# Attention with two expert layers: q and k laid out as dims by tokens, and another share-out of the low parts

### What is the reference?

```python
# attention: 2 batches, 8 heads, 768 tokens, 64 dims; proj has 6 columns
q_bits = (einsum('bhsd,dk->bhsk', q, proj) > 0)        # the same for k
mask = q_bucket[:, :, :, None] == k_bucket[:, :, None, :]
scores = where(mask, scale * q @ k.T, -1e9)
scores -= max(scores)
attn = exp(scores); attn /= sum(attn) + 1e-9
x = (attn @ v) as [1536 tokens, 512]
# dense layer, d_ff 2048
h = x @ w_in
x = (h * sigmoid(h)) @ w_out
# experts: tokens with x @ w_skip > 0 go to the best of 8 experts, weighted by its gate
out[t] = x[t] + gate_w[t] * (relu(x[t] @ w1[e]) @ w2[e])
```

### What does the change do?

The host lays q and k out as (head, dim) by token, so that a pair of heads loads as 128 rows and needs no transposes; the items "T" are gone. ScalarE copies the high parts of q and k straight from the loaded rows, and GpSimd subtracts their low parts (before: VectorE, from PSUM). In pair 0 the projection is one float32 product on the loaded rows. In four steps of a pair the full exponential is written back over the scores in PSUM and VectorE subtracts there; the other eight stay GpSimd's, and in the last pair the two engines alternate. In a step of VectorE's the score bank is free only when the subtraction is done. Four maxima matmuls and the last turn move from one pair's steps into the first two steps of the next. At the beginning TensorE gets products of zeros between its own, and the constants come in other pieces; behind the last pair the first dense tile comes ahead of the last two steps' values instead of between them.

```diff
-STEP_ITEMS = [_T[0:2], _T[2:4], _J[0:2], _J[2:4], _M[0:3], _M[3:6], _M[6:9], _M[9:12],
-              _M[12:14] + _MT[0:1] + _M[14:15], _M[15:18], _M[18:21], _M[21:24]]
+STEP_ITEMS = [[], [], [], _J[0:2], _J[2:4], _M[0:3], _M[3:6], _M[6:9], _M[9:12],
+              _M[12:13] + _MT[0:1] + _M[13:14], _M[14:17], _M[17:20]]
+LEFT_ITEMS = [_M[20:23], _M[23:24] + _MT[1:2]]
+FIRST, STEADY, LAST = range(3)
+HIGH_AT = (2, 3), (0, 1)
+LOW_AT = (2, 3), (1, 2)
+VALUES_AT = 6, 3
+LOW_ON_DVE = (4, 5, 8, 9), (1, 2, 3, 4), (1, 3, 5, 7, 9, 11)
...
-        raw_q = sb("raw_q", [P, KT, 2, D], F32, am)
+        raw_q = sb("raw_q", [P, S], F32, am)
...
+            def nothing(out, start, stop):
+                pe.matmul(out, spare[:, 0:out.shape[0]], spare[:].unsqueeze(1).to_broadcast([P, HALF // P, P]),
+                          start=start, stop=stop)
             def prep(p, u, idx):
-                if kind == "T":
...
-                    for j in range(3):
-                        rows = raw[:, 3 * h + j].rearrange("p a d -> p (a d)")
-                        last = pe.transpose(bank[:, j * P:(j + 1) * P], rows, ident)
+                if kind == "J" and isinstance(p, int) and p == 0:
...
+                    last = pe.matmul(bank[:, 0:HALF], proj_f[:, "qk".index(x), :], raw[:, cols], start=True, stop=True)
...
                     for i in range(KT // 2, KT):
+                        if i > KT // 2:
+                            for _ in range(2):
+                                nothing(value_ps[0:SHIFT_ROW + 1, 1, 0:HALF], False, False)
                         last = own_shift_row(i)
...
             def scores(p, u, s, kind):
                 pe.wait_ge(exp_done, STEPS * p + s + 1)
+                if s >= 2 and s - 2 in LOW_ON_DVE[kind]:
+                    wait_low(pe, p, s - 2, kind)
...
                 if isinstance(p, int) and (p, s) == (0, 0):
+                    for _ in range(3):
+                        nothing(work_ps[:, 0, 0:HALF], True, True)
                     pe.wait_ge(own_shift, 2)
...
             def exponentials(p, s, kind):
-                act.wait_ge(probs_ready, STEPS * p + s + 1)
-                act.activation(probs[s % 2][:, :, 0:HALF], score_ps[s % 2][:, :, 0:HALF], ACT.Exp,
+                on_dve, turn = low_turn(p, s, kind)
+                if on_dve:
+                    full = score_ps[s % 2]
+                else:
+                    act.wait_ge(probs_pool, turn + 1)
+                    full = probs[LOW_ON_POOL[kind].index(s) % 2]
+                act.activation(full[:, :, 0:HALF], score_ps[s % 2][:, :, 0:HALF], ACT.Exp,
                                scale=float(D) ** -0.5).then_inc(exp_done, 1)
...
             # VectorE
             def low_exponentials(p, s):
                 dve.wait_ge(exp_done, STEPS * p + s + 3)
-                dve.tensor_tensor(probs_lo[s % RING][:], probs[s % 2][:], probs_hi[s % RING][:].bitcast(F32),
-                                  ALU.subtract).then_inc(probs_ready, 1)
+                dve.tensor_tensor(probs_lo[s % RING][:, :, 0:HALF], score_ps[s % 2][:, :, 0:HALF],
+                                  probs_hi[s % RING][:, :, 0:HALF].bitcast(F32), ALU.subtract).then_inc(probs_dve, 1)
...
             # GpSimd
+            def split_low(p, x):
+                raw, j = raw_q if x == "q" else raw_k, "qk".index(x)
+                for h in (0, 1):
+                    cols = slice(h * HALF, (h + 1) * HALF)
+                    pool.wait_ge(hi_ready, NX * p + _X.index((x, h)) + 1)
+                    pool.tensor_tensor(lo_rows[:, j, cols], raw[:, cols], hi_rows[:, j, cols].bitcast(F32),
+                                       ALU.subtract).then_inc(lo_ready, 1)
...
-            for _ in values(PAIRS - 1, 1, STEPS - 2):
-                pass
             hidden(0, 0, 0)
-            for _ in values(PAIRS - 1, 1, STEPS - 1):
-                pass
+            for s in (STEPS - 2, STEPS - 1):
+                for _ in values(PAIRS - 1, 1, s, LAST):
+                    pass
```

More of the change, by code:

```diff
@@ L70 @@
 C_N = C_SLOT + P
-_T = [("T", 0, x, h) for x in "qk" for h in (0, 1)]
+_X = [(x, h) for x in "qk" for h in (0, 1)]
 _J = [("J", 0, x, h) for x in "qk" for h in (0, 1)]
@@ L93 @@
 _FIRST = [(0, i) for i in range(AHEAD, NI)]
-_SECOND = [(1, i) for i in range(NI - 1)]
+_SECOND = [(1, i) for i in range(LEFT)]
+_CUTS = [0, 2, 4, 8, 12, 16, 19, 22, LEFT]
 FIRST_TODO = ([_FIRST[len(_FIRST) * s // _SPLIT:len(_FIRST) * (s + 1) // _SPLIT] for s in range(_SPLIT)]
-              + [_SECOND[len(_SECOND) * s // (STEPS - _SPLIT):len(_SECOND) * (s + 1) // (STEPS - _SPLIT)]
-                 for s in range(STEPS - _SPLIT)])
+              + [_SECOND[a:b] for a, b in zip(_CUTS[:-1], _CUTS[1:])])
 def item_of(p, idx):
@@ L105, in at, with low_turn @@
     return (FIRST_AT if isinstance(p, int) and p == 0 else AT)[item]
[L110 to L114, removed]
+PLACES = [(), (), (), (2, 6), (2, 6), (1, 4, 7), (1, 4, 7), (1, 4, 7), (1, 4, 7),
+          (0, 5, 8), (1, 4, 7), (1, 4, 7)]
+LEFT_PLACES = [(1, 4, 7), (0, 6)]
+NX = len(_X)
+FIRST, STEADY, LAST = range(3)
[3 more added lines that the diff above has]
+LOW_ON_DVE = (4, 5, 8, 9), (1, 2, 3, 4), (1, 3, 5, 7, 9, 11)
+LOW_ON_POOL = tuple(tuple(s for s in range(STEPS) if s not in mine) for mine in LOW_ON_DVE)
+def low_turn(p, s, kind):
+    on_dve = s in LOW_ON_DVE[kind]
+    of = LOW_ON_DVE if on_dve else LOW_ON_POOL
+    return on_dve, len(of[STEADY]) * p + of[kind].index(s)
 LAG = 2
@@ L363, in work_banks, with wait_low @@
             return banks[idx % len(banks)], len(banks)
+        def wait_low(engine, p, s, kind):
+            on_dve, turn = low_turn(p, s, kind)
+            if on_dve:
+                engine.wait_ge(probs_dve, turn + 1)
+            else:
+                engine.wait_ge(probs_pool, turn + 3)
         def part_to(queue, dst, below, part, j, a, signal):
@@ L396, in load_qk, with spread_features @@
             def load_qk(head, s=(qk_in, qk_in)):
-                for raw, rows, signal in ((raw_q, q_t, s[0]), (raw_k, k_t, s[1])):
-                    for a in (0, 1):
-                        sp.dma_start(raw[:, :, a, :], rows[:, bass.ds(head + a, 1), :].rearrange("p o (j d) -> p (o j) d", d=D)).then_inc(signal, 16)
+                for raw, rows, signal in ((raw_q, q, s[0]), (raw_k, k, s[1])):
+                    sp.dma_start(raw[:], rows[bass.ds(head * D, P), :]).then_inc(signal, 16)
             def load_v(head):
                 sp.dma_start(raw_v[:].rearrange("p (a j) d -> p a (j d)", a=2), v_t[:, bass.ds(head, 2), :]).then_inc(v_in, 16)
[L404 to L408, removed]
+            def spread_features(p, u, a):
+                sp.wait_ge(hi_ready, NX * p + 2)
+                part_to(sp, q_mask[a], 0, hi_rows, 0, a, feature_in[a])
+                sp.wait_ge(hi_ready, NX * p + NX)
+                part_to(sp, k_mask[u][a], 0, hi_rows, 1, a, feature_in[a])
             def spread_parts(p, u, a):
-                sp.wait_ge(work_free, NI * p + NTI)
+                sp.wait_ge(lo_ready, NX * p + NX)
                 parts_to(sp, u, a)
@@ L458, in attention_loads @@
                     load_next_v(p, u, next_hp)
+                spread_features(p + 1, 1 - u, 0)
                 lay_shift(p, u, 1)
-                spread_features(p + 1, 1 - u)
+                spread_features(p + 1, 1 - u, 1)
                 if not first:
                     gather_sums(p - 1)
+                spread_parts(p + 1, 1 - u, 0)
+                if not first:
+                    store_inverse(p - 1)
                 spread_query_masks(p + 1, 1 - u)
@@ L711, in prep, with scores @@
                 last.then_inc(work_full, 1)
-            def scores(p, u, s):
+            def scores(p, u, s, kind):
                 a, j = divmod(s, KT)
@@ L733, in scores, with values @@
                     yield
-            def values(p, u, s, first=False):
+            def values(p, u, s, kind):
                 a, j = divmod(s, KT)
@@ L738, in values @@
                     pe.wait_ge(v_ready, 2 * p + 2)
-                pe.wait_ge(probs_ready, STEPS * p + s + 3)
+                wait_low(pe, p, s, kind)
                 hi, lo = probs_hi[s % RING], probs_lo[s % RING]
                 for h in (0, 1):
-                    if j == 0 and not (first and a == 0):
+                    if j == 0 and not (kind == FIRST and a == 0):
                         pe.wait_ge(sums_read, 4 * p + 2 * a - 1 + h)
@@ L751, in values, with pair @@
                         yield
-            def pair(p, u, first=False, with_prep=True):
+            def pair(p, u, kind=STEADY):
+                first, with_prep = kind == FIRST, kind != LAST
                 for s in range(STEPS):
@@ L759, in pair @@
                     else:
-                        todo = [(0, NI - 1)] if s == 0 else []
-                        places = [LEFT_PLACE] if s == 0 else []
+                        todo = [(0, idx) for idx in LEFT_TODO[s]] if s < len(LEFT_TODO) else []
```

(88 more changed lines are left out.)

99 lines of the change are left out of this document (45 added, 54 removed).

### Where does the old version spend its time?

One profiled execution on the slowest core, in us unless ns is written; L12 is line 12 of the kernel. 1 busy time (PEld: TensorE's weight loads), 2 busy tenths in 40 slices (PEclk: granted clock), 3 DMA queues, 4 the chain that ended last, 5 costly groups with the idle time before them and its releaser, 6 DMA issues.

```text
span 642.8 us, 10813 instructions
## 1 busy us (share of the span) xinstructions
PE 627.2 (98%) x3306; PEld 554.7 (86%) x3306; DVE 410.2 (64%) x741; ACT 393.0 (61%) x604; POOL 368.3 (57%) x260
## 2 busy tenths in 40 slices
PE   8899999999999999999999999999999999999996
PEld 6789999999999988888888888888888889889885
DVE  6687768686867777343334777336768447777682
ACT  3466777777778779444445665446656453767761
POOL 3567889898989874365555445554445824322321
PEclk9799999999999999999999999999999989999999
DMA  7866778695958753244345544454435656999710
GB/s 169 150 156 167 158 178 183 153 223 134 233 129 208 163 130 87 67 155 130 114 134 145 163 131 153 141 202 156 128 132 150 202 207 233 405 397 399 272 53 26
DMA packets 98076, 111.18 MB, mean 173 GB/s; under 512 B 36849, under 2 KB 63819, under 8 KB 98044
## 3 DMA queue, kind: packets, MB, share of 16 engines
q1 hardware_dynamic: 95522, 106.12, 57.9%
q0 software_dynamic: 1600, 3.10, 1.3%
q10 hardware_dynamic: 922, 1.57, 1.1%
HBM read 76.58 MB, written 13.45 MB: 140 GB/s over the span
## 4 chain that ended last, share of the span: by engine, by line
PE 59%; issue 20%; POOL 12%; DVE 4%; ACT 2%; DMA 1%; POOLq 1%; SPq 0%; ACTq 0%; DVEq 0%
PE value_ps L747 14%; POOL wo_lo L1788 7%; PE bank L996 6%; PE work_ps L703 6%; PE score_ps L729 5%; PE score_ps L724 5%; PE bank L821 5%; POOL wi_lo L1784 4%; PE bank L1036 3%; PE bank L1007 3%; PE work_ps L688 2%; PE bank L982 1%; PE bank L832 1%; PE bank L831 1%; PE bank L833 1%
## 5 line engine op out<-in xcount | busy, mean ns | idle before, releaser
L1755 POOL TENSOR_TENSOR probs_lo<-probs,probs_hi 128x772 fp32r<-128x772 f32 x84 | 159.6, 1902 | 36.3 <-ACT probs L1113 36.3
L1111 ACT ACTIVATE probs_hi<-score_ps 128x768 fp32r<-128x768 f32 x96 | 78.4, 817 | 53.2 <-PE score_ps L729 52.7
L1379 DVE TENSOR_REDUCE half_max<-work_ps 128x1 f32<-128x384 f32 x180 | 96.4, 553 | 22.4 <-PE work_ps L703 17.5
L1788 POOL TENSOR_TENSOR wo_lo<-raw_rows,wo_hi 128x512 fp32r<-128x512 f32 x48 | 62.2, 1296 | 82.0 <-ACT wo_hi L1181 81.9
L1482 DVE TENSOR_TENSOR gf<-bank,sig 128x512 f32<-128x512 f32 x48 | 33.2, 691 | 99.2 <-ACT sig L1195 99.2
L1784 POOL TENSOR_TENSOR wi_lo<-raw_rows,wi_hi 128x512 fp32r<-128x512 f32 x48 | 70.3, 1464 | 42.9 <-ACT wi_hi L1134 40.8
L1195 ACT ACTIVATE sig<-bank 128x512 f32<-128x512 f32 x48 | 28.7, 598 | 101.8 <-PE bank L821 101.7
L1113 ACT ACTIVATE probs<-score_ps 128x768 f32<-128x768 f32 x96 | 77.8, 811 | 0.0
L747 PE MATMUL value_ps<-probs_hi,v_hi 128*128 128x386 f32 x192 | 67.1, 350 | 2.5 <-DVE probs_lo L1402 1.4
L703 PE MATMUL work_ps<-k_mask,q_mask 76*128 76x384 f32 x184 | 65.5, 358 | 1.4 <-DVE half_max L1379 0.8
L747 PE MATMUL value_ps<-probs_lo,v_hi 128*128 128x386 f32 x192 | 66.6, 347 | 0.0
(11 more groups left out here) (238 smaller groups left out, 1386.5 us busy)
## 6 DMA issues: line engine op xcount, KB each, us to landing
w_raw<-in_moe_w SPq DMA_DIRECT2D x8, 2048.0 KB, 12.5
raw_rows<-in_moe_w_in SPq DMA_DIRECT2D x48, 256.0 KB, 2.9
raw_rows<-in_moe_w_out SPq DMA_DIRECT2D x48, 256.0 KB, 2.6
w_raw<-in_moe_w SPq DMA_DIRECT2D x16, 512.0 KB, 3.5
w_more<-in_moe_w SPq DMA_DIRECT2D x4, 2048.0 KB, 13.0
q_hh<-hi_rows SPq DMA_DIRECT2D x30, 192.0 KB, 3.5
expert_rows<-pad_rows SPq DMA_DIRECT2D x19, 257.0 KB, 4.9
raw_q<-in_q SPq DMA_DIRECT2D x16, 192.0 KB, 3.4
```

The lines of the kernel that those rows point to most:

```text
L1111: act.activation(probs_hi[s % RING][:, :, 0:HALF], score_ps[s % 2][:, :, 0:HALF], ACT.Exp, scale=float(D) ** -0.5)
L1379: dve.tensor_reduce(half_max[a][:, x, h:h + 1], ps, AX.X, ALU.max).then_inc(work_free, 1)
L1755: pool.tensor_tensor(probs_lo[s % RING][:], probs[s % 2][:], probs_hi[s % RING][:].bitcast(F32), ALU.subtract).then_inc(probs_ready, 1)
L1788: pool.tensor_tensor(wo_lo[:, s, :], raw_out[:, s, :], wo_hi[:, s, :].bitcast(F32), ALU.subtract).then_inc(wo_ready, 1)
```

### What were the times without the change?

| | before |
|---|---|
| time, median of 3 runs | 644.75 us (643.65 to 645.96) |
| profiled execution | 644.73 us, span 642.8 us |
| PE busy | 627.2 us (98%) |
| DVE busy | 410.2 us (64%) |
| ACT busy | 393.0 us (61%) |
| POOL busy | 368.3 us (57%) |
| granted TensorE clock, mean | 0.992 |

### Did it help?

Change in run time: +0.37%.

The changed kernel takes 647.37 us (median of 8 runs, 644.94 to 649.8), the kernel before 644.62 us beside it (643.17 to 646.64): a ratio of 1.0037, 95% interval 1.0019 to 1.0055. It is slower by a little under 3 us, where 16 us less were forecast. The profiled execution took 647.90 us, its span is 645.8 us.

The account below looks back on a forecast made before the run. The prediction took TensorE alone to set the pace in the middle of attention. Gains of 9 + 2.5 + 1.5 + 4 = 17 us, less 1.5 us for new waits, gave 629 us, range 622 to 638.

Parts of the forecast that it names:

- 1.5 us taken off for waits that did not come: On VectorE: new waits of scores, since a score bank comes free only after its subtraction; 1.5 us off the gain.
- What leaves TensorE's stream there leaves the time: Middle of attention: q and k transposes leave TensorE, 1.3 us per pair, 9 us for seven pairs, unless another engine binds.
- The beginning: 2.5 us: Before the masks: transposes, ScalarE's copies and 1.02 us of reads leave the chain, two loads replace four; about 2.5 us.
- 1.5 us for the clock: From 12 to 27 us: if zero products hold up the 0.80 clock, 1 to 3 us gained; 1.5 in the sum.
- The last pair: 4 us forecast: Last pair: GpSimd-to-VectorE hand-over is broken up and the first dense tile fills the wait for the last exponentials; 4 us.
- 1 us estimated: VectorE's four subtractions per pair, twice the size with one operand in PSUM, were put at 1 us each.
- the way feared most: Score-bank wait costs TensorE over 2 us in each of eight pairs, its clock falls; about 655 us; chance of slower 0.08.

### Why was the prediction wrong?

The forecast was 629 us, from 644.75; 647.4 was measured. Of the 18 us between them about 8.3 are two new waits that the forecast did not have, 8.4 are middle pairs that hardly got shorter, and 3.5 are the last pair; 1.5 us taken off for waits that did not come, and a beginning 0.5 us better than forecast once the waits are gone, stand against them.

**The main cause of a slower kernel: two waits in the order of other engines' work.** The change moved the split of pair 1's q, ScalarE's copy of its high part, from step 4 to step 2 of pair 0. There ScalarE waited 4.23 us in the profiled execution for transfers of pair 0 that still read the rows; the exponentials behind it waited too, TensorE stood still for 4.92 us and then ran at the lower clock for some 4 us (13 products 0.32 us apart instead of 0.176). Not every execution has this wait: two of five traces with this beginning do not, and in them TensorE stands 2.2 us or more for the first scores instead. And it gave GpSimd half the low exponentials of the last pair, so the subtractions that the first dense tile needs end only at 260.5 us, 2.6 us after TensorE is ready. With the rows of pair 0 in a place of their own the kernel took 643.3 us, with GpSimd's subtractions ahead of its last low exponential 643.25, with both 639.05, which is 0.9921 (0.9895 to 0.9948) of the kernel before: without the two waits the change is a gain of 5.6 us. The prediction looked for new waits only where scores wait for VectorE and took off 1.5 us for them; it did not follow what an instruction moved forward on ScalarE, or put in front on GpSimd, holds up behind it. The Trainium skill, "PSUM — Partial Sum Buffer", section "Engine vs sequencer instructions", says that the queues of these engines are strictly first in, first out. The trace agrees: the scores of step 2 were there at about 24.0 us, and ScalarE, idle in front of the split, took them up at 28.82.

**"What leaves TensorE's stream there leaves the time": 9 us forecast for the middle pairs (7.9 of it in the six measured here), 0.6 measured.** This is the step of the forecast itself that failed most. It took TensorE, busy for 90.00 of 90 us, for the only bound, because ScalarE was busy for 69.50 us and GpSimd for 80.76. But the 1.3 us of transposes per pair stood in steps 0 and 1, and there other engines are as full as TensorE. Steps 0 and 1 of one pair, before and in the changed kernel (us, then busy us of PE, PEld, DVE, ACT, POOL, then clock, DMA, GB/s):

```profile
146.14:150.82 4.68, 4.68 (x31) 4.59 (x30) 3.39 (x7) 4.63 (x9) 4.35 (x4) 1.00 0.50 129
175.99:180.63 4.64, 4.02 (x24) 3.62 (x23) 3.39 (x8) 4.60 (x9) 4.64 (x4) 1.00 0.69 178
```

TensorE has less to do there, and the time is the same: ScalarE (4.63 and 4.60 us) and GpSimd (4.35 and 4.64) fill it. ScalarE works there without a break in the changed kernel (timeline):

```profile
174.76 0.51 ACT L1168 CAST xt_hi<-xf 128x384 f32 x1
175.16 0.94 ACT L1134 CAST hi_rows<-raw_q 128x384 fp32r<-128x384 f32 x2
175.99 0.82 ACT L1145 ACTIVATE probs_hi<-score_ps 128x768 fp32r<-128x768 f32 x1
176.70 0.82 ACT L1152 ACTIVATE probs<-score_ps 128x768 f32<-128x768 f32 x1
177.38 0.94 ACT L1134 CAST hi_rows<-raw_k 128x384 fp32r<-128x384 f32 x2
178.20 0.84 ACT L1145 ACTIVATE probs_hi<-score_ps 128x768 fp32r<-128x768 f32 x1
178.90 0.84 ACT L1152 ACTIVATE score_ps<-score_ps 128x768 f32<-128x768 f32 x1
179.76 0.85 ACT L1162 ACTIVATE den<-value_ps 1x384 f32<-1x384 f32 x2
180.63 0.81 ACT L1145 ACTIVATE probs_hi<-score_ps 128x768 fp32r<-128x768 f32 x1
```

and TensorE waits at its end for the sums (den, which ScalarE reads out of PSUM):

```profile
180.60 0.41 PE L779 MATMUL value_ps<-probs_hi,v_hi 128*128 128x386 f32 x1 [0.62 <-ACT den L1162]
```

Copies of 0.92 us that nobody reads, put on ScalarE at a pair's beginning, lengthened it by 0.8 us in the one passage without a late transfer and by 0.6 in two others; put in step 6 they lengthened nothing. So ScalarE is a bound at a pair's beginning, with 0.1 to 0.3 us to spare. It is not alone: GpSimd is as full there, and of six pairs TensorE's wait at this place ends four times with ScalarE's sums and twice with GpSimd's low part. No run added work to GpSimd, so its share is read from the trace only.

It is not the whole reason either. With 1.4 us of zero products per pair put back in the same steps, 1.0 us showed, so TensorE had only about 0.4 us to spare; and pairs 1 to 5 then took 30.3 to 30.5 us, where the kernel before, with a like amount of TensorE work, took 29.7. About 0.7 us per pair is thus lost to the new layout of the work in other ways. In that trace two delays in each pair make up about 0.5 us of it: scores that wait for VectorE's subtraction (0.23 to 0.33 us) and the first value product of a head (0.21 us). In the changed kernel itself late transfers come on top: TensorE waits for shift_rows once, for 1.12 us, and in five of six other traces of it and its edited forms one to three times in six pairs, for 0.3 to 1.0 us; the kernel before has no such wait of over 0.2 us. The change puts the turn that these rows come from one step later (step 9 for 8), which would explain it, but no run put it back. How the 0.7 us divide stays open.

**The beginning: 2.5 us and 1.5 us for the clock forecast; 0.6 us later to the first exponential, and 0.5 us longer in pair 0.** The chain lost the transposes, copies and subtractions, but got four float32 products that take 2.93 and 1.20 us on it, and the load of the constants ahead of them; that price was left out. The granted clock from 12 to 27 us was 1.00 instead of 0.80 in the profiled execution, but the zero products did not ensure it: of seven traces with them four show 1.00 and three 0.69 to 0.71. Once ScalarE's wait was gone and the clock stayed up, pair 0 took 33.22 us instead of 37.89, 4.7 less, and the beginning with pair 0 was 4.5 us shorter than before, close to the 4 that were forecast for both. In the kernel before, 18 products between 21.2 and 27.9 us came 0.32 us apart instead of 0.176, so the low clock cost an estimated 2.6 us there; no run separates the clock from the rest of the gain, and that the two forecasts add up to about the right sum is in part luck.

**The last pair: 4 us forecast, 2.4 us lost; with both waits taken away 0.5 gained.** The hand-over from GpSimd's subtraction (1.87 us) to VectorE's (1.75 us), read from the chain, was not TensorE's loss: its waits in the last pair before add up to 2.5 us (0.32, 0.46, 0.39 and 1.37). The term was sized from the length of pieces on the chain and not from the idle time of the engine that sets the pace.

**What was right.** VectorE's subtraction from PSUM takes 958 ns (1 us estimated), and the way feared most, score banks that come free late because of it (over 2 us in each pair), did not come about: in 90 us of middle pairs TensorE's score loads wait 0.2 us for it, which the group by line shows (the last column is idle time, then its releasers). With TensorE filled up by zero products the same wait shows at 0.23 to 0.33 us per pair, so it is there, but small.

```profile
L754 PEld LDWEIGHTS score_ps<-q_hh,k_hl 128*128 128x128 f32 x74 | 13.7, 189 | 1.9 <-ACT probs L1152 1.4 <-issue 0.2 <-DVE probs_lo L1434 0.2
```

### What carries over to other kernels?

An engine that is busy for 100% of a stretch need not be the only bound: before work is taken from it, look at the steps from which it goes, and whether another engine has idle time in just those steps. When an instruction moves forward in an engine's order, ask what it waits for at its new place, and what then waits behind it; here two such waits cost 8.3 us, more than the 5.6 us that the change saves without them. Size the gain of a wait from the idle time of the engine that sets the pace, not from the lengths of the pieces on the chain.

### What did the runs show of the hardware?

VectorE's subtraction of 128x768 float32 values takes 958 ns with one operand in PSUM; with both in SBUF, 128x772 take 964 ns in the median of twelve in the kernel before (945 to 1823 ns, the 1.75 us on the chain among the long ones), so the operand in PSUM costs nothing more here. GpSimd needs 1.92 to 1.94 us for the latter. Four float32 products of 128x384 keep TensorE busy from 6.21 to 10.97 us at the beginning, at a granted clock of 1.00, about 1.2 us each; the three fp32r products that each of them replaces take 0.53 us (0.176 each). After a single stop of 4.92 us TensorE ran 13 products at the lower level of its clock (1.2 of 2.4 GHz); in the trace without the stop the granted clock was 1.00 in the same stretch.
